# Attention, routing and experts on one core: units two ahead, stores from ScalarE, three wide rounds, one branch at the end

## What was changed

- Attention: VectorE works two units ahead, not three; ScalarE issues the stores of the rows; the shared pieces are loaded at spread places of a chunk, their high parts made one chunk later, the last three in the second block; the last turned bank is another one, and TensorE turns the extremes of the logits inside the last unit. The second unit's data is loaded in two parts, and TensorE runs filling products between the first units.
- Routing: the first phase keeps four rounds of 31 cuts; each later one takes three rounds of 99 cuts, compared in 15 and 9 tiles, and computes its choice and cuts at the end of the phase before.
- GpSimd: the low part of a shared piece waits for the value product of five blocks earlier instead of one, an expert piece is made in two halves, and their order in the first expert changes.
- All programs of layers, exact routing and layers again stand in one block behind one branch per engine.

```diff
@@ attention, sync @@
-                    store(i, j)
-                if i < CH - 1:
-                    gated(i)
+                    if j == 0 and i > 0:
+                        if i > 1:
+                            sp.wait_ge(w.gated_high_ready[1], i - 1)
+                        w.load_gated(sp, i - 1, 1)
+                    if j == 2:
+                        if i > 0:
+                            sp.wait_ge(w.gated_high_ready[0], i)
+                        w.load_gated(sp, i, 0)
@@ attention, vector @@
-            for u in range(3):
+            for u in range(2):
                 decays(u)
                 undecays(u)
...
+                if u + 2 < UNITS:
+                    decays(u + 2)
                 if u == 0:
-                    mask_scores(0, 0)
-                if u + 3 < UNITS:
-                    decays(u + 3)
-                if u + 1 < UNITS:
-                    mask_scores((u + 1) // B, (u + 1) % B)
-                if u + 3 < UNITS:
-                    undecays(u + 3)
-                if u <= UNITS - B:
-                    advance(u // B, u % B)
+                    dve.wait_ge(mask_in, 16)
+                mask_scores(u // B, u % B)
+                if 1 <= u <= UNITS - B + 1:
+                    advance((u - 1) // B, (u - 1) % B)
+                if u + 2 < UNITS:
+                    undecays(u + 2)
@@ attention, scalar @@
+            def store(i, j):
+                u, b, c = unit(i, j)
+                act.wait_ge(y_copied, u + 1)
+                act.dma_start(x_rows[b, c], y_rows[b % 2][:]).then_inc(stored[b % 2], 16)
...
-                if j % B in split_after:
-                    w.split_gated_high(act, i, split_after[j % B])
+                if j in split_after:
+                    w.split_gated_high(act, i - 1, split_after[j])
@@ attention, tensor @@
                 outputs(i, j, first_chunk)
+                if ends:
+                    pe.wait_ge(state_ready, UNITS - B + 1)
+                    quick.turn_ends(pe)
...
-            quick.begin_tensor(pe)
+            quick.spread_ends(pe)
             pe.wait_ge(y_cols_copied, UNITS)
-            pe.wait_ge(lg_copied, UNITS - 1)
-            gate_and_turn(CH - 1, B - 1)
+            pe.wait_ge(k_tok_ready, UNITS - B + 2)
+            gate_and_turn(CH - 1, B - 1, last_turned_out)
@@ routing @@
+FINE_CUTS = 100
+FINE_ROUNDS = 3
+FINE_TILES = (slice(0, 15), slice(15, TILES))
...
-    STEPS_A_PHASE = 2 * ROUNDS + 7
+    TAKE = 3 * FINE_ROUNDS
+    STEPS_A_PHASE = TAKE + 7
...
+    def compare(self, dve, tiles, cuts):
+        n = cuts.shape[-1]
+        tc = [P, tiles.stop - tiles.start, n]
+        dve.scalar_tensor_tensor(out=self.at_row[:, tiles, 0:n], in0=self.best[:, tiles].unsqueeze(2).broadcast_to(tc),
+                                 scalar=self.base[:, 0:1], in1=cuts.unsqueeze(1).broadcast_to(tc),
+                                 op0=ALU.subtract, op1=ALU.is_ge).then_inc(self.over_cut_ready, 1)
...
+        if s % 3 == 0 and 0 < s <= take:
+            self.raise_base(dve, self.rounds_before(p) + n, self.fine_cuts[:, n - 1, 0:1])
+        if s % 3 < 2 and s < take:
+            self.compare(dve, FINE_TILES[s % 3], self.fine_cuts[:, n, :])
+        if s % 3 == 2 and s < take:
+            self.find_full(dve, self.rounds_before(p) + n + 1, FINE_CUTS - 1)
...
+        if s == take + 6:
+            self.choose(dve)
@@ layers, gpsimd @@
             def split_low(p, m):
                 pool.wait_ge(w_high_ready, FC * p + m + 1)
-                pool.tensor_tensor(w.low[:, m % RING, :], w.raw[:, m % RING, :],
-                                   w.high[:, m % RING, :].bitcast(F32), ALU.subtract).then_inc(w_low_ready, 1)
+                for n in range(2):
+                    cols = slice(n * DM, (n + 1) * DM)
+                    part = pool.tensor_tensor(w.low[:, m % RING, cols], w.raw[:, m % RING, cols],
+                                              w.high[:, m % RING, cols].bitcast(F32), ALU.subtract)
+                part.then_inc(w_low_ready, 1)
...
-                        if j >= 2:
-                            pool.wait_ge(v_ready, j - 1)
+                        if j >= 6:
+                            pool.wait_ge(v_ready, j - 5)
                         w.split_gated_low(pool, j)
-                        if 6 <= j < 6 + RING - 1:
-                            split_low(e + 1, j - 6)
+                        if GC - 3 <= j < GC - 1:
+                            split_low(e + 1, j - GC + 3)
...
                 gather(e + 1, 2 * e + 2)
+                if split_gated:
+                    split_low(e + 1, RING - 2)
                 split_low(e + 1, RING - 1)
@@ layers, scalar @@
+            if not again:
+                w.split_gated_high(act, CH - 2, 1)
+                for r in range(2):
+                    w.split_gated_high(act, CH - 1, r)
@@ build @@
-        layers(nc, x_rows, stored, slot_token, order, failed, w, quick, out, again=False)
-        exact_routing(nc, logits, consts, slot_token, order, failed)
-        layers(nc, x_rows, stored, slot_token, order, failed, w, quick, out, again=True)
+        first = layers(nc, ctx, x_rows, stored, slot_token, order, w, quick, out, again=False)
+        exact = exact_routing(nc, ctx, logits, consts, slot_token, order)
+        again = layers(nc, ctx, x_rows, stored, slot_token, order, w, quick, out, again=True)
...
+        with nc.Block() as block:
...
+            @block.tensor
+            def _(pe):
+                first.tensor(pe)
+                with pe.If(has_failed(pe, quick) > 0):
+                    meet(pe, first_done)
+                    exact.tensor(pe)
+                    meet(pe, exact_done)
+                    again.tensor(pe)
```

More of the change, by code:

```diff
@@ L153, in load_next @@
                 load(u)
[L155 to L162, removed]
+            load_next(3)
+            for b in range(1, B):
+                load_v(b, b)
+            load_next(4)
+            quick.load(sp, consts)
             for i in range(CH):
@@ L338, in _ @@
             for j in range(B):
-                step(CH - 1, j, ahead=False, split_after={0: 0, 1: 1})
-            y_copy(CH - 1, B - 1)
-            lg_copy(CH - 1, B - 1)
+                step(CH - 1, j, ahead=False, split_after={1: 0})
+            act.wait_ge(y_turned, UNITS)
+            lg_copy(CH - 1, B - 1, last_turned_out)
+            y_copy(CH - 1, B - 1, last_turned_out)
+            store(CH - 1, B - 1)
         @block.tensor
@@ L422, in step, with fill @@
                     front(i, j + 2, keys=keys)
+            def fill(count):
+                for n in range(count):
+                    pe.matmul(ps_y_cols[:, 0:512], warm[:, 0, 0:P], warm, start=True, stop=True)
             pe.wait_ge(zeroed, 2)
[L426 to L430, removed]
+            fill(WARMUPS)
+            for j in range(2):
+                front(0, j, started=False)
+                fill(FILL[j])
             for j in range(B):
@@ L629, in set_up @@
             pool.memset(ap[:], value).then_inc(self.ready, 1)
+        for n in range(FINE_ROUNDS):
+            pool.memset(self.fine_scale[:, n:n + 1], float(FINE_CUTS) ** -(n + 1)).then_inc(self.ready, 1)
     def set_up_tables(self, pool):
@@ L691, in end_first_phase, with rounds_before @@
         self.start = sum(self.at) - QUICK_LINKS
[L693 to L704, removed]
     def begin_phase(self, p):
         self.at[:] = [p * QUICK_LINKS + self.start, 0]
+    def rounds_before(self, p):
+        return FINE_ROUNDS * p + ROUNDS - FINE_ROUNDS
@@ new lines, in raise_base, with first_rounds_vector @@
+    def raise_base(self, dve, rounds, step):
+        dve.wait_ge(self.cut_found, rounds)
+        self.link(dve, dve.scalar_tensor_tensor(out=self.base[:], in0=self.ps_full, scalar=step, in1=self.base[:],
+                                                op0=ALU.mult, op1=ALU.add))
+    def first_rounds_vector(self, dve):
+        for n in range(ROUNDS):
+            if n > 0:
+                self.raise_base(dve, n, self.cuts[:, n - 1, 0:1])
+            for i in range(2):
+                self.compare(dve, slice(i * TILES // 2, (i + 1) * TILES // 2), self.cuts[:, n, :])
+            self.find_full(dve, n + 1, CUTS - 1)
+        self.raise_base(dve, ROUNDS, self.cuts[:, ROUNDS - 1, 0:1])
@@ new lines, in first_rounds_tensor @@
+    def first_rounds_tensor(self, pe):
+        for n in range(ROUNDS):
+            for i in range(2):
+                pe.wait_ge(self.over_cut_ready, 2 * n + i + 1)
+                for t in range(i * TILES // 2, (i + 1) * TILES // 2):
+                    mm = pe.matmul(self.ps_count[0:CUTS - 1, :], self.at_row[:, t, 0:CUTS - 1], self.choice[:, t, :],
+                                   start=(t == 0), stop=(t == TILES - 1))
+            mm.then_inc(self.cuts_counted, 1)
+            pe.wait_ge(self.cut_full_ready, n + 1)
+            pe.matmul(self.ps_full, self.cut_full[0:CUTS - 1, 0:1].broadcast_to([CUTS - 1, P]),
```

(169 more changed lines are left out.)

411 lines of the change are left out of this document (200 added, 211 removed).

## The computation

```python
for t in range(S):                                   # B=4, H=8, S=768, D=48
    state = alpha[:, :, t, :, None] * state + np.einsum('bhd,bhe->bhde', k[:, :, t], v[:, :, t])
    y[:, :, t] = np.einsum('bhd,bhde->bhe', q[:, :, t], state)
x = y.transpose(0, 2, 1, 3).reshape(3072, 384)

logits = x @ w_gate                                  # E=8 experts, capacity 3072 / 8 = 384
order = np.argsort(-logits.flatten())                # best pairs first; a token once, an expert up to its capacity
for idx in order:
    tok, e = (int(idx) // E, int(idx) % E)
    if assigned[tok] >= 0 or counts[e] >= cap:
        continue
    assigned[tok] = e
    counts[e] += 1
h = np.maximum(x[mask] @ w1[e], 0.0)                 # for each expert, 384 -> 1024
out[mask] = h @ w2[e]                                # 1024 -> 384

g = x @ w_gate2                                      # then one shared gated layer, 384 -> 1536
return (g / (1 + np.exp(-g)) * (x @ w_val)) @ w_out  # 1536 -> 384
```

## Where the time went without the edit

| | before |
|---|---|
| median of 3 runs | 914.92 us (912.38 to 915.49) |
| profiled execution, its own time | 914.68 us |
| profiled execution, span | 912.9 us |
| busy: TensorE, VectorE, ScalarE, GpSimd | 853.5, 512.2, 280.4, 253.2 us |
| VectorE busy between 50 and 100 us | 48.63 us |
| TensorE busy between 150 and 170 us | 6.47 us, granted clock 0.51 |
| TensorE busy between 500 and 700 us | 200.00 us, granted clock 1.00 |
| DMA share between 50 and 100 us | 0.91, 336 GB/s |
| out store, issue to landing | 2.6 us |

### One profiled run, no edit

One profiled execution on the slowest core, in us unless ns is written; L12 is line 12 of the kernel. 1 busy time (PEld: TensorE's weight loads), 2 busy tenths in 40 slices (PEclk: granted clock), 3 DMA queues, 4 the chain that ended last, 5 costly groups with the idle time before them and its releaser, 6 DMA issues.

```text
span 912.9 us, 17432 instructions
## 1 busy us (share of the span) xinstructions
PE 853.5 (94%) x6582; PEld 801.4 (88%) x6582; DVE 512.2 (56%) x1057; ACT 280.4 (31%) x505; POOL 253.2 (28%) x200
## 2 busy tenths in 40 slices
PE   6999996699969999999999999999999999999991
PEld 4788874399869999999999999999999999999991
DVE  6999985637824464457445634664365536533330
ACT  1344441223214232422332332333233332333210
POOL 2322210165944023403240414050305130522001
PEclk8999997699979999999999999999999999999996
DMA  8789960400310022003200410030013002300000
GB/s 333 267 331 334 337 220 35 153 13 23 100 43 26 0 91 72 27 0 103 60 26 0 129 42 18 20 127 26 17 63 101 17 9 69 95 26 1 1 1 29
DMA packets 25858, 77.27 MB, mean 85 GB/s; under 512 B 3808, under 2 KB 10464, under 8 KB 22880
## 3 DMA queue, kind: packets, MB, share of 16 engines
q1 hardware_dynamic: 22752, 67.39, 21.2%
q0 software_dynamic: 3072, 9.44, 3.3%
HBM read 67.38 MB, written 9.44 MB: 84 GB/s over the span
## 4 chain that ended last, share of the span: by engine, by line
PE 74%; POOL 3%; DVE 2%; issue 1%; DMA 1%; ACT 0%; POOLq 0%; ACTq 0%
PE ps_up L1572 44%; PE ps_acc L1572 26%; PE ps_turn L818 2%; POOL gated_low L1231 2%; POOL w_low L1375 1%; PE ps_turn L1578 1%; PE ps_turn L838 0%; PE ps_turn L823 0%; DVE quick_at_row L794 0%; DMA x_tok<-x_rows,slot_token 0%; DMA x_tok<-x_rows,from_rows 0%; DVE quick_over_cut L740 0%; POOL out L1397 0%; PE ps_up L1578 0%; POOL x_tok L1369 0%
## 5 line engine op out<-in xcount | busy, mean ns | idle before, releaser
L1375 POOL TENSOR_TENSOR w_low<-w_raw,w_high 128x768 fp32r<-128x768 f32 x60 | 130.3, 2178 | 256.3 <-ACT w_high L1463 255.9
L1572 PE MATMUL ps_up<-z_high,gated_high 128*128 128x384 f32 x576 | 197.5, 343 | 0.2 <-DVE z_low L1530 0.2
L1572 PE MATMUL ps_up<-z_high,gated_low 128*128 128x384 f32 x576 | 195.7, 340 | 0.0
L1572 PE MATMUL ps_up<-z_low,gated_high 128*128 128x384 f32 x576 | 194.0, 337 | 0.0
L1572 PEld LDWEIGHTS ps_up<-z_high,gated_high 128*128 128x128 f32 x576 | 108.7, 189 | 0.9 <-issue 0.5
L1572 PEld LDWEIGHTS ps_up<-z_low,gated_high 128*128 128x128 f32 x576 | 108.7, 189 | 0.0
L1572 PEld LDWEIGHTS ps_up<-z_high,gated_low 128*128 128x128 f32 x576 | 108.6, 189 | 0.0
L1535 DVE TENSOR_TENSOR act_out<-ps_up,act_out 128x384 f32<-128x384 f32 x96 | 53.5, 558 | 94.5 <-ACT act_out L1479 92.7
L1482 ACT CAST u_high<-act_out 128x384 fp32r<-128x384 f32 x96 | 49.2, 513 | 170.5 <-DVE act_out L1539 170.5
L1572 PE MATMUL ps_acc<-gated_high,u_high 128*128 128x384 f32 x288 | 97.5, 339 | 1.8 <-DVE u_low L1542 1.8
L1572 PE MATMUL ps_acc<-gated_high,u_low 128*128 128x384 f32 x288 | 96.8, 336 | 0.0
(11 more groups left out here) (164 smaller groups left out, 1433.0 us busy)
## 6 DMA issues: line engine op xcount, KB each, us to landing
w_raw<-in_experts SPq DMA_DIRECT2D x64, 384.0 KB, 3.1
qka_in<-in_qka SPq DMA_DIRECT2D x23, 1026.0 KB, 8.4
gated_raw<-in_gated SPq DMA_DIRECT2D x12, 576.0 KB, 6.6
v_in<-in_v SPq DMA_DIRECT2D x24, 192.0 KB, 8.3
x_rows<-y_rows SPq DMA_DIRECT2D x24, 192.0 KB, 5.0
qka_in<-in_qka SPq DMA_DIRECT2D x1, 512.0 KB, 5.5
out<-o_tok,to_rows POOLq DMA_INDIRECT x24, 2.6
x_tok<-x_rows,from_rows POOLq DMA_INDIRECT x21, 3.2
```

The lines of the kernel that those rows point to most:

```text
L1375: pool.tensor_tensor(w.low[:, m % RING, :], w.raw[:, m % RING, :], w.high[:, m % RING, :].bitcast(F32), ALU.subtract).then_inc(w_low_ready, 1)
L1572: mm = pe.matmul(acc, lhs[a], rhs[b], start=(first and i == 0), stop=(last and i == 2))
```

## Timing with the edit

Run time went down by 4.4%.

| | before | after |
|---|---|---|
| median, 4 runs each | 914.86 us (912.38 to 915.49) | 873.82 us (872.32 to 874.86) |
| ratio, with its 95% interval | | 0.9555 (0.9531 to 0.9579) |
| profiled execution, its own time | 914.68 us | 874.86 us |
| its span | 912.9 us | 873.0 us |
| first compare of the routing begins | 148.94 us | 139.56 us |

What follows compares the result with a forecast made beforehand. Bound by VectorE in attention, TensorE in the expert layers, and serial chains between and behind them. Savings of 7 + 2 + 9 + 2 + 6 = 26 us, less 2 us for replacement waits, give 914.9 - 24 = 891 us, range 882 to 902 us.

Steps and rivals of the forecast that it cites:

- the four places: Attention's end and start, the first expert's gather, routing rounds and the tail: 7 + 2, 9, 2 and 6 us off.
- the rounds: Routing: three rounds of 99 cuts replace four of 31; VectorE pays more, TensorE loses one counting round; 2 us off.
- the tail: Behind the last store: 13 us are ends of blocks and branches; one branch in place of three blocks, 6 us off.
- attention: End: ScalarE's 4.72 us wait and late turn of extremes go, 7 us off; start: VectorE's data wait, 2 us.
- the gather of the second expert: First expert: GpSimd five blocks ahead starts the gather before TensorE asks, removing its 8.3 us wait; 9 us off.
- The strongest way to the other side: Routing: 42 wide compares outlast the slack by 0.8 us each, TensorE loses 34 us, about 925 us; chance of slower 0.03.

## Review

### Why the prediction named the right places and was too small

The forecast was 891 us, 24 us faster, within 882 to 902 us; measured were 873.8 us, 41 us faster. The direction held, and each of the four places gave time; two of the four sizes did not hold.

**What made the kernel faster.** Four things, 8 to 12 us each in the profiled executions: the start and end of attention 9.5 us, GpSimd's earlier work for the second expert 8 us, the cheaper routing rounds 12 us, and one block in place of three at the end 10.4 us. With the three blocks put back alone the changed kernel took 884.9 us; with GpSimd held one block ahead again, 881.2 us; and with only the shape of two routing products changed, the kernel before went from 914.2 to 905.1 us.

**The step that failed first: the rounds, forecast at 2 us in all.** The forecast let three rounds of 99 cuts replace four of 31, credited TensorE with one counting round less, and spent its care on whether VectorE's wider compares fit. They fit: the time from one expert to the next fell from 88.44 to 86.40 us, the same in each of five experts, and TensorE waits for nothing there. But the round was priced far too low. Two microseconds over seven phases are 0.29 us for the dropped round. By the chain of the kernel before, a round costs 1.23 us: its 24 counting products took 0.69 us, and the nine expert products behind them 1.79 us instead of 1.56 us; the single product that spreads the result took 0.11 us, and the nine behind it 1.76 us. At that price one round less in seven phases is already 8.6 us. After the change a round costs 0.89 us and there are three. The forecast left out the shape altogether: 31 columns of weights and 31 rows of contraction, among products of 128 by 128. With four rounds kept and both made 128, the time from expert to expert was 87.27 us, so the shape gives 1.17 us and the dropped round 0.87 us, over seven phases some 12 to 14 us together. The Trainium skill, page "TensorEngine Tiling (Array Packing)", section "Key Properties", says that changing the tiling mode drains TensorE. The traces agree with such a cost at both edges: 0.25 us of idle time ahead of a narrow or low weight load against 0.16 us ahead of a full one, and 0.09 us more in the group behind it, while the load itself took 94 ns for 31 columns and 96 ns for 128. That the mode is what changes there, no trace shows.

**The second: the tail, forecast at 6 us, measured 10.4 us.** Of the 13 us between the landing of the last store and the end, one block in place of three was expected to keep 7 us. It kept 2.8 us: from the end of the last store's issue to the end of the span 15.75 us became 5.4 us, 2.6 us of them the landing. Putting the two blocks back, with nothing else changed, brought 16.0 us again. Each extra block that is skipped costs 5.3 us in the mean ((16.0 - 5.4) / 2, with one more branch among the two), though none of its work runs.

**The size that held, in part by luck: attention, forecast at 9 us (7 at its end, 2 at its start), measured 9.5 us.** At the start VectorE's waits for incoming data in the first 40 us fell from 4.9 to 1.9 us, and its last keys came 2.8 us earlier. From there to the first compare of the routing the time fell by 6.5 us. The forecast put much of the end down to ScalarE's wait of 4.72 us for a late piece of weights. With those pieces made later alone, the first compare came 3.5 us earlier than in the trace of the kernel before. But in two kernels with only the routing products widened, and attention as before, it came 2.3 us earlier too, because TensorE's outputs there ran 1.08 us at full clock and not 1.95 us, and began 0.8 us sooner. So 2.3 of the 6.5 us stand in one trace of the kernel before and not in two others with the same attention, and the wait for the late piece is worth 1.2 us against those two, 3.5 us at most. The rest lies in the order of units and of the last turns, which was read from the traces and not tried alone. A term that was missed: the first expert's 18 products now took 4.95 us instead of 3.38 us, at a granted clock of 0.67 instead of 1.00, and so hid what the cheaper rounds saved between the first expert's first product and its first low part (28.46 us before, 28.54 us after).

**What held: the gather of the second expert, forecast at 9 us.** The forecast was that GpSimd, allowed five blocks ahead instead of one, would gather the second expert's rows before TensorE asks for them. The time from the first expert to the second fell by 10.05 us; taking off the 2.04 us that every expert gained leaves 8.0 us. With GpSimd held one block ahead again and nothing else changed, TensorE waited 6.0 us for the gathered rows, this stretch took 8.0 us more and the kernel 7.4 us more. About 1 us of the expected gain was given back in another wait: TensorE stood 2.3 us, 1.4 us before, for a low part that took VectorE 3.87 us instead of 0.56 us.

**The strongest way to the other side,** wide compares that outlast TensorE's slack, did not come. A compare of 15 tiles took up to 2.57 us, yet in the five experts in the middle TensorE waited for nothing, and in the whole kernel the low part of an expert's hidden layer held it up once, for 0.2 us.

### What to carry to other kernels

Price a small product that stands among large ones by what it does to the chain, the time of the group behind it included, and not by its own duration. If it is narrower or lower than its neighbours, try it at their full shape with unused columns or zero rows: here that gave more (1.17 us an expert) than the round that was removed behind it (0.87 us). And before a wait or a slow group of one trace is given a price, look whether another trace of the same code shows it. And look behind the last useful instruction: code that is skipped still has its price when it stands in a block of its own.

### What the runs showed of the hardware that was not expected

- A weight load took 94 ns for 31 columns and 96 ns for 128 in bf16, but a narrow or low product among full ones cost 0.09 us going in and 0.09 us coming out, for a single product as for 24.
- Two more blocks that are skipped, with one more branch, cost 10.6 us, 5.3 us each in the mean.
- VectorE's low part took 3.87 us in one place, against 0.56 us elsewhere. Timeline of the changed kernel there:

```profile
244.13 3.87 POOL L1438 TENSOR_TENSOR w_low<-w_raw,w_high 128x384 fp32r<-128x384 f32 x4
244.57 3.87 DVE L1602 TENSOR_TENSOR u_low<-act_out,u_high 128x384 fp32r<-128x384 f32 x1 [0.58 <-ACT u_high L1538]
```

  GpSimd ran four half pieces back to back, and VectorE's instruction, which reads two tiles of SBUF, ended 0.44 us after the last of them. The Trainium skill, page "SBUF — State Buffer", section "🔬 SBUF: two separate sides", says that the two engines share one pair of ports, held by one of them for a whole instruction, when a VectorE instruction with two inputs in SBUF meets a GpSimd instruction that reads it. The timeline agrees with VectorE being shut out, but here it was shut out over four instructions, not one, and the same again (3.89 us) with the three blocks put back; no run took this overlap away, so the cause is argued and not shown.
- The first expert's 18 products took 3.38 and 3.36 us at a granted clock of 1.00 in two of seven traces, and 4.85 to 4.95 us at 0.66 to 0.67 in the other five. In the two the filling products ahead had run at 0.79 and 0.85, in the five at 0.94 to 1.00. When the expert starts does not decide it: the 3.36 us stand in the kernel with GpSimd held one block ahead, where it starts at 169.54 us, between the 168.91 us of the changed kernel and the 178.45 us of the kernel before.
